# Moving the second pair's weight sums behind a later token product

**Profiler page.** The page is one execution under the profiler, slowest core; times in us unless marked ns, Lnnn a source line. Parts: engine busy times, 40 slices in busy tenths (PEclk is TensorE's granted clock), DMA queues, the critical chain, the costliest instruction groups (busy, mean ns, idle before and its releaser), DMA issues.

```text
span 492.9 us, 8877 instructions
## 1 busy us (share of the span) xinstructions
PE 479.4 (97%) x3310; PEld 427.7 (87%) x3310; DVE 273.7 (56%) x650; ACT 208.3 (42%) x443; POOL 229.2 (47%) x244
## 2 busy tenths in 40 slices
PE   6999999999999999999999799999999999999997
PEld 4787888889888899998888698899899898899895
DVE  6778876876673337653221256656943658443324
ACT  5898776777763332113331333122413223232210
POOL 4554564544342779207883699755224222232200
PEclk9999999999999999999999999999999999999999
DMA  6664333432201433102772243313132111221002
GB/s 217 227 206 138 109 108 121 128 111 88 87 2 49 128 114 103 32 1 85 249 256 87 86 128 110 104 57 105 54 108 86 63 44 43 87 86 65 1 0 85
DMA packets 28365, 48.81 MB, mean 99 GB/s; under 512 B 3105, under 2 KB 9249, under 8 KB 28321
## 3 DMA queue, kind: packets, MB, share of 16 engines
q1 hardware_dynamic: 28176, 48.23, 30.4%
q10 hardware_dynamic: 144, 0.00, 0.0%
HBM read 41.93 MB, written 6.29 MB: 98 GB/s over the span
## 4 chain that ended last, share of the span: by engine, by line
PE 93%; DVE 3%; DMA 1%; ACT 1%; issue 1%; POOL 0%; DVEq 0%
PE bank L1217 25%; PE bank L1218 25%; PE bank L1219 25%; PE bank L1299 5%; PE bank L1256 4%; PE bank L1232 3%; PE bank L1233 2%; PE bank L1291 1%; PE bank L1272 1%; DMA stage<-parked 1%; PE bank L1505 1%; DVE masked L968 1%; DMA par_i<-params 1%; PE bank L1264 0%; POOL sw_lo L647 0%
## 5 line engine op out<-in xcount | busy, mean ns | idle before, releaser
L647 POOL TENSOR_TENSOR sw_lo<-stage,sw_hi 128x512 fp32r<-128x512 f32 x32 | 43.4, 1376 | 113.7 <-ACT sw_hi L735 113.7
L772 ACT ACTIVATE probs<-masked,small 128x288 f32<-128x288 f32 (+1 forms) x96 | 49.0, 512 | 31.3 <-DVE small L968 29.2
L609 POOL TENSOR_TENSOR k_lo<-k_raw,k_hi 128x512 fp32r<-128x512 f32 x23 | 29.7, 1291 | 60.2 <-ACT k_hi L701 60.2
L1217 PE MATMUL bank<-hch_hi,wc_hi 128*128 128x512 f32 x144 | 56.4, 392 | 0.0
L1218 PE MATMUL bank<-hch_lo,wc_hi 128*128 128x512 f32 x144 | 56.4, 392 | 0.0
L1219 PE MATMUL bank<-hch_hi,wc_lo 128*128 128x512 f32 x144 | 56.0, 389 | 0.0
L968 DVE CUSTOM_DVE_ANT_0 masked<-bank,masks 128x288 f32<-128x288 f32 (+1 forms) x96 | 40.7, 425 | 23.3 <-PE bank L1233 20.8
L1142 DVE TENSOR_TENSOR st<-bank,st 128x512 f32<-128x512 f32 x16 | 11.1, 691 | 49.4 <-PE bank L1219 49.4
L1232 PE MATMUL bank<-k_hi,q_st 128*128 128x288 f32 (+1 forms) x96 | 35.1, 367 | 3.3 <-DVE q_st L952 2.7
L628 POOL TENSOR_TENSOR wc_lo<-stage,wc_hi 128x512 fp32r<-128x512 f32 x24 | 33.0, 1376 | 2.0
L751 ACT ACTIVATE hch_hi<-bank 128x256 fp32r<-128x256 f32 x16 | 6.1, 383 | 64.6 <-PE bank L1219 64.6
(11 more groups left out here) (176 smaller groups left out, 1400.4 us busy)
## 6 DMA issues: line engine op xcount, KB each, us to landing
stage<-w_c SPq DMA_DIRECT2D x36, 256.0 KB, 2.9
stage<-parked SPq DMA_DIRECT2D x32, 256.0 KB, 2.6
k_raw<-kT SPq DMA_DIRECT2D x23, 256.0 KB, 2.8
q_raw<-qT SPq DMA_DIRECT2D x23, 256.0 KB, 3.2
v_sl<-vL SPq DMA_DIRECT2D x12, 264.0 KB, 2.9
parked<-sw_raw SPq DMA_DIRECT2D x6, 512.0 KB, 3.9
outT<-out_sb SPq DMA_DIRECT2D x11, 256.0 KB, 2.2
stage<-w_sp SPq DMA_DIRECT2D x12, 192.0 KB, 2.6
```

The costliest lines, as they stand in the source:

```text
L609: pool.tensor_tensor(k_lo[:, hs, c0:c0 + P], raw, k_hi[:, hs, c0:c0 + P], ALU.subtract).then_inc(k_ready, 1)
L647: pool.tensor_tensor(lo, staged(n), hi, ALU.subtract).then_inc(w_lo_ready, 1)
L772: act.activation(probs[:, n % N_PROB, 0:w], masked[:, n % N_MASKED, 0:w], ACT.Exp, bias=least[:, n % 8:n % 8 + 1], scale=-1.0).then_inc(ex ...
L1217: pe.matmul(out, a_hi, b_hi, start=first, stop=False, skip_group_check=skip)
```

**Timings so far.**

| what | before |
|---|---|
| median of 3 runs | 491.66 us (491.61 to 491.87) |
| profiled execution's own time | 494.7 us |
| span of the profile | 492.9 us |
| TensorE matmuls busy | 479.4 us (97%) |
| VectorE / ScalarE / GpSimd busy | 273.7 / 208.3 / 229.2 us |
| chain that ended last | PE 93%, DVE 3%, DMA 1%, ACT 1%, issue 1% |

**Computes.**

```python
x = attention(q, k, v)            # B 2, H 8, S 768, D 64; 4 sinks and a window of 128
# gated unit: d_model 512, d_ff 1024
h = np.maximum(x @ w_in, 0.0); u, v = halves(h)
v_n = (v - mean(v)) / np.sqrt(var(v) + 1e-6)
v_s = np.einsum('ts,bsd->btd', w_spatial, v_n) + b_spatial[None, :, None]
y = (u * v_s) @ w_out
# mixer: token width 256, channel width 1536
h = np.maximum(y.transpose(0, 2, 1) @ w_tok1, 0.0) @ w_tok2
u = y + h.transpose(0, 2, 1)
return u + np.maximum(u @ w_ch1, 0.0) @ w_ch2
```

**Change tried.** The pieces of pair 3's weight sums (`N_PLAIN + 1`) go through the staging ring behind the first four pieces of the down-projection and no longer ahead of them. ScalarE takes their high parts behind unit ("p", 1, 0, 3), the twelfth of the sixteen "p" products in the order of the list (the last of the first token half of the second batch), and no longer right behind those of pair 2, which follow the last "t" product. All instructions stay, and only their order differs.

```diff
@@ def build: the order of the pieces
             make_pieces(p)
         channel_up_pieces(0, PH_Y)
         sum_pieces(N_PLAIN)
+        channel_down_pieces(0, 4)
         sum_pieces(N_PLAIN + 1)
-        channel_down_pieces(0, 4)
         channel_up_pieces(1, (ready, index[("p", 0, 1, KT - 1)] + 1))
         channel_down_pieces(4, 6)
         channel_up_pieces(2, PH_P)
@@ ScalarE, behind each unit
                 if u == ("t", B - 1, TOK // P - 1):
                     sums_high(N_PLAIN)
+                if u == ("p", 1, 0, KT - 1):
                     sums_high(N_PLAIN + 1)
                 if u == ("h", 0, 1):
                     input_sums_high(0, range(4))
```

**Outcome.** Faster: a run takes 0.62% less time than it did.

The median of six runs is 489.76 us (489.31 to 490.30), against 491.72 us for the kernel before (490.89 to 491.87). The medians are 1.96 us apart, and their quotient is 0.9960. The estimated ratio is 0.9938 with a 95% interval of 0.9911 to 0.9965, that is 1.7 to 4.4 us: the kernel is faster, and the difference of the medians lies at the low end of what the interval allows. That is the direction of the forecast, but 3.2 us above its 486.6 and outside its range.

What follows compares the result with a forecast made beforehand. TensorE was taken as the bound where the change acts, but for one wait; 3.48 us of wait plus 1.60 of slow clock, 5.1 us, would all reach the end, giving 486.6 us, between 486.0 and 488.6.

Steps and rivals of the forecast that it cites:

- The mechanism: After the mixer's first half: ScalarE waits for the fourth sum piece, delaying TensorE's bank at the second half's fifth product, 3.48 us.
- The first term: Ahead of the fifth product of the token mixer's second half: TensorE's wait of 3.48 us goes.
- The second term: Behind that wait, from 281.70 us: 3.20 us at clock 0.50 would take 1.60 at full clock, saving 1.60 us.
- No work is added, and GpSimd catches up: No matmul, split or transfer added; GpSimd reaches the up-projection's second block some 3 us later, absorbed by 8.52 us idle.
- The rival of the forecast: Late piece unstaged behind the product: ScalarE blocks, TensorE waits as before, GpSimd 3 us behind; about 493 us (slower: 0.02).

**Why the forecast had the direction and missed the size.**

The change gains what TensorE had waited at the fifth product of the token mixer's second half. That is about 1.3 us in two of three traces of the kernel before and nothing in the kernel after. The forecast priced this wait at 5.1 us, with the slow clock behind it, from the one trace in which it was 3.48 us.

- **The mechanism was right.** The forecast said that ScalarE is held by the fourth piece of the weight sums, which doesn't fit in the staging ring of three, and that TensorE waits for a bank in consequence. With only that fourth high part moved behind the twelfth product, TensorE no longer waited at the fifth (the kernel took 494.68 us even so, for GpSimd fell behind and TensorE waited 3.21 us at 329). With the hold-up made longer (the pieces reordered, ScalarE's work left in place) the wait grew to 8.29 us and the time to 500.88 us, 9.1 above before. In the traces 7.0 us more of wait and 1.6 us of slow clock made the rest of the execution 8.5 us longer.
- **The first term, 3.48 us of wait, was mis-sized, and this is the main cause of the shortfall.** The kernel before waits about 1.3 us in two more traces of it (1.26 and 1.28), since the piece's fetch landed in 2.58 and 2.60 us there, not in the 4.80 of the trace that the forecast was read from. The changed kernel has no wait. From the last product of the mixer's first half to the end, before takes 217.6 and 217.5 us in those two traces and after 216.0: about 1.5 us gained, against a measured difference of the medians of 1.96 (1.7 to 4.4 by the interval of the ratio). In the trace that the forecast was read from the same stretch takes 221.3 us, 5.3 above after, which is the forecast's 5 us.
- **The second term, 1.60 us of slow clock, was in one trace of before out of three.** Behind the waits of 1.26 and 1.28 us the granted clock stayed at 1.00. It was 0.50 behind the wait of 3.48 us, 0.50 behind waits of 3.15 and 3.21 us and 0.51 behind the one of 8.29 us in other orders of the program. So the second term came only with the long wait and hung on the first. By the Trainium skill, page "TensorE: Matmul & The Clock Gate", section "What's actually happening", the clock has two levels, 1.2 GHz after idling and 2.4 GHz when busy. The trace agrees on the two levels, with 0.50 and 1.00 of full speed.
- **The step that failed was to take one execution's wait as that of the median.** The times before showed the warning: the profiled execution took 494.7 us while the three timed runs lay between 491.61 and 491.87. Some 3 us of that execution could not be in the runs that the change would be measured against. Taking 3.0 off the forecast gain of 5.1 leaves 2.1 us and 489.6 us, where 489.76 was measured. That it comes so close is in part chance, for the stretch with the wait was 3.7 us longer in that trace than in the two others, and 5.1 less 3.7 gives 490.3.
- **"No work is added, and GpSimd catches up" held, with less room than was said.** GpSimd did start the up-projection's second block at 292.8 us, near the forecast 292, and both late high parts found their pieces staged. But it had started it at 286.6 and 288.0 us in the two traces of before with the short wait, not at 288.7, and there it stood idle 6.75 and 6.82 us before the next pair's sums, not 8.52. Only 0.86 us of that were left. The reordering of the pieces is what kept it there. With the high parts moved and the pieces left in their old order, GpSimd stood until 289.3 us with the weight pieces still to do; TensorE then waited 1.66 us for a weight at 312 us and 3.15 us for ScalarE at 331 us, and the kernel took 496.41 us, 4.6 above the 491.81 of before. Either half of the change alone makes the kernel slower.
- **The rival of the forecast**, that the late piece isn't there when ScalarE asks for it behind the product, didn't come: ScalarE took both high parts at 289.10 us and was at the next product at 290.14.
- **Left open:** why the fetch took 4.80 us. It was no single event: with only the fourth high part moved, the same fetch took 4.7 us, and nothing waited for it. Holding back all loads of the ring behind it changed the time by nothing measurable (ratio 1.0015, 0.9985 to 1.0045) and the piece landed in 2.78 us. By the Trainium skill, page "DMA: Bandwidth & Descriptors", section "Latency and other measured facts", an access to HBM takes 0.2 us on average and 2 us at high load. These figures are 1.8 us apart and the landings 2.2; no run here shows that load was the cause. How often the long landing comes is open too. Beside the runs with the loads held back, 4 of 13 timed runs of the kernel before took 493.42 to 495.27 us, as long as the traced one or nearly so, but so did 5 of the 10 with the loads held back, and the changed kernel was not timed beside them. The 0.4 us between the 1.5 us of the traces and the 1.96 of the medians isn't attributed either: executions of before also differ ahead of this place, by 1.3 us in two traces.

**What to carry to other kernels.**

Before a wait in a trace is priced, compare the profiled execution's own time with the timed runs; if it lies above all of them, part of a wait in it may be missing from the median, and a fetch far above the usual landing of its size (4.80 against 2.6 us) is the first to suspect. When an engine's instructions are moved to a later place, the staging ring's order must move with them, or the ring's consumer stands in front of the moved piece with all else behind it. After such a move, read how much of the consumer's old idle time is left, for that is the room for the next one.

**What the runs showed of the hardware that was not expected.**

- The same 256 KB fetch out of DRAM, with the next load issued 1.2 us behind it, landed in 2.58, 2.60 and 4.80 us in three traces of one kernel, and in 4.7 us with only the fourth high part moved. Where it was slow, the two loads issued behind it were slow too: 4.2 and 3.6 us, and 4.1 and 3.5, against 3.4 and 3.1, and 3.4 and 3.2.
- Waits of TensorE of 1.26, 1.28 and 1.66 us left the clock at 1.00. The waits of 3.15, 3.21, 3.48 and 8.29 us were each followed by about 3.2 us at half the clock, which adds about 1.6 us.
- The mean clock of an execution says little of its time: the trace of before with the lowest mean, 0.990, has the shortest span, 489.1 us. Its slow stretch lies in the first 20 us (0.74), where TensorE is busy for 13.90 us only.
